# The queue of weight loads filled by homes, halves, quarters and laid-out rows; P's spread by two single-pass products and the first step's g ahead of the second half of P

## What was changed

Four things are changed.

- Loads of w1 and w2. The last group of turned tokens gets a buffer of its own (xT_last), and w1 of expert 7 is loaded in two halves, each as soon as the logits that read its half of xT are made. The second matrices of experts 4 to 7 are loaded in quarters instead of halves: the first quarters wait for the first quarter of the first layer's first pass over w1, and so on.
- Rows of w_in and w_out. Both are laid out on the host, so that each transfer reads 8 KB in one piece for each partition, where it read pieces of 2 KB.
- P's spread. The part of P is split into a rounded high half (ScalarE) and a low half (VectorE), and two products of type fp32r with a rounded 0/1 matrix take the place of one product of type f32. VectorE makes that matrix once, ahead of the experts' copies.
- Order. TensorE makes parts 0, 1 and 2 of P before the first spread, and part 3 before the first h; the spreads of parts 1 to 3 stand between and behind the first three h. ScalarE and VectorE follow: g of the first step comes ahead of the halves of P's parts 1 to 3.

```diff
@@ -143,6 +143,7 @@
         pall = place("pall", [P, 2], F32)
+        spreader = place("spreader", [P, P], F32R)
         lT = place("lT", [P, 2, P], F32)
@@ -158,6 +159,11 @@
         front = place("front", [P, DM], F32, mask_at)
+        xT_last = place("xT_last", [P, 4, P], F32, mask_at)
+
+        def turned(g, f):
+            return xT_last[:, f, :] if g == NG - 1 else xT[:, g % 2, f, :]
+
         cc4 = [place("cc40", [P, 4, 4, 32], F32, dd_at), place("cc41", [P, 4, 4, 32], F32, mask_at)]
@@ -173,7 +179,8 @@
         Pst = place("Pst", [P, FF], F32R, slabC[4] + 4 * FF)
-        Pp = place("Pp", [P, FF], F32, slabC[5])
+        Pp_high = place("Pp_high", [P, FF], F32R, slabC[5])
+        Pp_low = place("Pp_low", [P, FF], F32R, slabC[6])
@@ -241,7 +248,7 @@
         xg_spread = [sem(f"xg_spread{n}") for n in range(2)]
-        hidden_half_used = sem("hidden_half_used")
+        w1_part_used = sem("w1_part_used")
@@ -267,6 +274,7 @@
         sums_ready = sem("sums_ready")
+        spreader_ready, P_low_ready = sem("spreader_ready"), sem("P_low_ready")
         out_stored = [sem(f"out_stored{n}") for n in range(4)]
@@ -376,32 +384,28 @@
             load_w1(sp, 6, w1_each_loaded[6], w1s[6][:])
-            sp.wait_ge(logits_ready, NG)
-            load_w1(sp, 7, w1_each_loaded[7], w1s[7][:])
+            for half in range(2):
+                c = slice(2 * half, 2 * half + 2)
+                sp.wait_ge(logitsT_ready, NG - 2 + half)
+                sp.dma_start(w1s[7][:, c], w1[7].rearrange("(p c) f -> p c f", c=4)[:, c]).then_inc(w1_each_loaded[7], 16)
             sp.wait_ge(front_in_ready, 1)
...
-            def half_w2(e, half):
-                c = slice(4 * half, 4 * half + 4)
-                sp.dma_start(w2s[e][:, c], w2[e].rearrange("(p c) d -> p c d", c=8)[:, c]).then_inc(w2_half_loaded[half], 16)
-
-            sp.wait_ge(hidden_half_used, 1)
-            for e in range(4, NE):
-                half_w2(e, 0)
-            sp.wait_ge(hidden_ready, 1)
-            for e in range(4, NE):
-                half_w2(e, 1)
+            for part in range(4):
+                c = slice(2 * part, 2 * part + 2)
+                sp.wait_ge(*((w1_part_used, part + 1) if part < 3 else (hidden_ready, 1)))
+                for e in range(4, NE):
+                    sp.dma_start(w2s[e][:, c], w2[e].rearrange("(p c) d -> p c d", c=8)[:, c]
+                                 ).then_inc(w2_half_loaded[part // 2], 16)
             def load_win(n):
-                f = slice(512 * n, 512 * n + 512)
-                sp.dma_start(win[n][:], w_in.rearrange("(p c) f -> p c f", c=4)[:, :, f]).then_inc(win_loaded[n], 16)
+                sp.dma_start(win[n][:], w_in[n]).then_inc(win_loaded[n], 16)
...
             for n in range(4):
-                sp.dma_start(wout[:, 4 * n:4 * n + 4], w_out[512 * n:512 * n + 512].rearrange("(c p) d -> p c d", p=P)
-                             ).then_inc(wout_loaded[n], 16)
+                sp.dma_start(wout[:, 4 * n:4 * n + 4], w_out[:, 4 * n:4 * n + 4]).then_inc(wout_loaded[n], 16)
@@ -653,7 +657,7 @@
                 for f in range(4):
-                    mm = pe.matmul(logits_of(NT - 1, 1), xT[:, (NG - 1) % 2, f, 0:P], phi_sb[:, f, :],
+                    mm = pe.matmul(logits_of(NT - 1, 1), turned(NG - 1, f), phi_sb[:, f, :],
                                    start=(f == 0), stop=(f == 3))
@@ -722,7 +726,7 @@
                 for j in range(4 if g and half == 0 else 0):
-                    pe.wait_ge(w1_each_loaded[4 + j], 16)
+                    pe.wait_ge(w1_each_loaded[4 + j], 32 if j == 3 else 16)
                 for c in range(2 * half, 2 * half + 2):
@@ -731,8 +735,8 @@
                             mm.then_inc(hidden_ready, 1)
-                        elif g == 0 and n == 1 and c == 1:
-                            mm.then_inc(hidden_half_used, 1)
+                        elif g == 0 and n == 1:
+                            mm.then_inc(w1_part_used, 1)
@@ -751,7 +755,7 @@
                 else:
-                    pe.wait_ge(w2_half_loaded[half], 64)
+                    pe.wait_ge(w2_half_loaded[half], 128)
                 for c in range(4 * half, 4 * half + 4):
@@ -786,9 +790,10 @@
-                pe.wait_ge(P_parts_copied, n + 1)
-                pe.matmul(cols(SPREAD_BANK[n], 512), cst[:, C_SPREAD:C_SPREAD + P], Pp[:, 512 * n:512 * n + 512],
-                          start=True, stop=True).then_inc(P_ready, 1)
+                at_n = slice(512 * n, 512 * n + 512)
+                pe.wait_ge(P_low_ready, n + 1)
+                pe.matmul(cols(SPREAD_BANK[n], 512), spreader[:], Pp_high[:, at_n], start=True, stop=False)
+                pe.matmul(cols(SPREAD_BANK[n], 512), spreader[:], Pp_low[:, at_n], start=False, stop=True).then_inc(P_ready, 1)
@@ -820,7 +825,7 @@
                     if c == 0 and i == 1:
-                        pe.wait_ge(*((P_halves_ready, t + 1) if t < 3 else (P_parts_copied, 4)))
+                        pe.wait_ge(*((P_halves_ready, t + 1) if t < 3 else (P_low_ready, 4)))
                     o = cols(t, 512)
@@ -845,18 +850,25 @@
-            for n in range(4):
+            def part_P(n):
                 pe.wait_ge(win_loaded[n], 16)
...
                 mm.then_inc(P_parts_ready, 1)
-                if n:
-                    spread(n - 1)
-                if n == 2:
-                    pe.wait_ge(cT_ready, NG)
-                    for c in range(3):
-                        hidden(1, c, 512)
+
+            pe.wait_ge(spreader_ready, 1)
+            part_P(0)
+            part_P(1)
+            part_P(2)
+            spread(0)
+            part_P(3)
+            pe.wait_ge(cT_ready, NG)
+            hidden(1, 0, 512)
+            spread(1)
+            hidden(1, 1, 512)
+            spread(2)
+            hidden(1, 2, 512)
             spread(3)
@@ -920,9 +932,9 @@
                     act.wait_ge(xT_ready, 4 * g + f + 1)
-                    if g >= 2:
+                    if 2 <= g < NG - 1:
                         act.wait_ge(logitsT_ready, g - 1)
-                    nc.scalar.copy(xT[:, g % 2, f, 0:n], cols(f, n)).then_inc(xT_copied_act, 1)
+                    nc.scalar.copy(turned(g, f), cols(f, n)).then_inc(xT_copied_act, 1)
             for b, (first, last) in enumerate(BLOCKS):
@@ -962,7 +974,7 @@
                 act.wait_ge(P_parts_ready, n + 1)
-                nc.scalar.copy(Pp[:, 512 * n:512 * n + 512], cols(n, 512)).then_inc(P_parts_copied, 1)
+                nc.scalar.copy(Pp_high[:, 512 * n:512 * n + 512], cols(n, 512)).then_inc(P_parts_copied, 1)
@@ -979,12 +991,12 @@
             parts_P(1)
+            parts_P(2)
             high_P(0)
-            parts_P(2)
+            parts_P(3)
+            squares(1, 0, 512)
             high_P(1)
-            squares(1, 0, 512)
             squares(1, 1, 512)
-            parts_P(3)
             high_P(2)
@@ -1124,9 +1136,9 @@
                     dve.wait_ge(xT_ready, 4 * g + f + 1)
-                    if g >= 2:
+                    if 2 <= g < NG - 1:
                         dve.wait_ge(logitsT_ready, g - 1)
-                    nc.vector.tensor_copy(xT[:, g % 2, f, 0:n], cols(f, n)).then_inc(xT_copied_dve, 1)
+                    nc.vector.tensor_copy(turned(g, f), cols(f, n)).then_inc(xT_copied_dve, 1)
@@ -1195,6 +1207,8 @@
             dve.wait_ge(expert_scale_ready, 1)
+            nc.vector.tensor_copy(spreader[:], cst[:, C_SPREAD:C_SPREAD + P]).then_inc(spreader_ready, 1)
+
             def spread_c(q):
@@ -1247,6 +1261,11 @@
+            def low_parts(n):
+                dve.wait_ge(P_parts_copied, n + 1)
+                nc.vector.tensor_tensor(Pp_low[:, 512 * n:512 * n + 512], cols(n, 512),
+                                        Pp_high[:, 512 * n:512 * n + 512].bitcast(F32), ALU.subtract).then_inc(P_low_ready, 1)
+
             def max_P(n):
@@ -1269,10 +1288,14 @@
+            low_parts(0)
+            low_parts(1)
+            low_parts(2)
             halves_P(0)
-            halves_P(1)
+            low_parts(3)
             times_h(1, 0, 512)
             difference(1, 0, 512)
+            halves_P(1)
             halves_P(2)
@@ -1382,14 +1405,22 @@
+def weight_layout(w_in, w_out):
+
+    DM, FF = w_in.shape
+    return {"moe2_w_in": w_in.reshape(P, DM // P, 4, FF // 4).transpose(2, 0, 1, 3),
+            "moe2_w_out": w_out.reshape(FF // P, P, DM).transpose(1, 0, 2)}
+
+
 def kernel(**inputs):
...
     laid_out = attention_layout(*(np.asarray(inputs[n], np.float32) for n in ("q_l", "k_l", "v_l", "q_g", "k_g", "v_g")))
-    for name in ("moe_phi", "moe_w1", "moe_w2", "moe2_w_in", "moe2_w_out"):
+    for name in ("moe_phi", "moe_w1", "moe_w2"):
         laid_out[name] = inputs[name]
+    laid_out.update(weight_layout(np.asarray(inputs["moe2_w_in"], np.float32), np.asarray(inputs["moe2_w_out"], np.float32)))
     arrays, args = {}, []
```

More of the change, by code:

```diff
@@ L60, in program @@
     NE, _, FE = w1.shape
-    FF = w_in.shape[1]
+    FF = w_out.shape[1] * P
     SCALE = D ** -0.5
```

## The program it belongs to

```python
def _moe_ref(x, phi, w1, w2):            # x 2304x512, phi 512x32, w1 8x512x1024, w2 8x1024x512
    logits = x @ phi
    d = np.exp(logits - logits.max(0, keepdims=True))
    d /= d.sum(0, keepdims=True) + 1e-09
    slot_input = (d.T @ x).reshape(E, S_per_e, D)
    for e in range(E):
        slot_out[e] = np.maximum(slot_input[e] @ w1[e], 0.0) @ w2[e]
    c = np.exp(logits - logits.max(1, keepdims=True))
    c /= c.sum(1, keepdims=True) + 1e-09
    return c @ slot_out.reshape(n_slots, D)

def _moe2_ref(x, w_in, w_out):           # w_in 512x2048, w_out 2048x512
    h = x @ w_in
    return (h - np.tanh(h)) @ w_out
```

## Baseline

| what | value |
|---|---|
| time, median of 3 runs (lowest to highest) | 323.86 us (323.02 to 324.29) |
| time of the profiled execution | 323.24 us |
| its span in the profile | 321.3 us |
| mean granted TensorE clock | 0.999 of full speed |
| TensorE matmuls busy | 309.0 us (96%) |
| VectorE busy | 208.6 us (65%) |
| ScalarE busy | 139.2 us (43%) |
| GpSimd busy | 64.8 us (20%) |
| read from HBM | 64.41 MB |
| w_in: 4 transfers of 1024 KB, median from issue to landing | 16.9 us |
| w_out: 4 transfers of 1024 KB, the same | 14.6 us |
| w1 and w2: 12 transfers of 2048 KB, 8 of 1024 KB, the same | 10.5 us, 13.0 us |

### Its profile

One profiled execution on the slowest core, in us unless ns is written; L12 is line 12 of the kernel. 1 busy time (PEld: TensorE's weight loads), 2 busy tenths in 40 slices (PEclk: granted clock), 3 DMA queues, 4 the chain that ended last, 5 costly groups with the idle time before them and its releaser, 6 DMA issues.

```text
span 321.3 us, 7823 instructions
## 1 busy us (share of the span) xinstructions
PE 309.0 (96%) x2987; PEld 220.2 (69%) x2987; DVE 208.6 (65%) x434; ACT 139.2 (43%) x293; POOL 64.8 (20%) x62
## 2 busy tenths in 40 slices
PE   7899999999999999999989999999999999999994
PEld 4577777777777785333233888878888888888883
DVE  3888988988988366621235878476666656666672
ACT  1466656766666442011127654252225222533431
POOL 0533543434434001000003995000000000000000
PEclk9999999999999999999999999999999999999999
DMA  7999999999997796999999300030003000300202
GB/s 237 377 370 362 353 362 418 378 373 405 374 391 266 292 386 252 396 365 422 407 387 387 123 2 0 0 132 2 0 0 133 0 0 0 134 1 0 98 2 73
DMA packets 19664, 69.56 MB, mean 216 GB/s; under 512 B 4016, under 2 KB 5552, under 8 KB 16048
## 3 DMA queue, kind: packets, MB, share of 16 engines
q1 hardware_dynamic: 19632, 69.14, 57.3%
HBM read 64.41 MB, written 4.46 MB: 214 GB/s over the span
## 4 chain that ended last, share of the span: by engine, by line
PE 79%; DMA 8%; DVE 7%; issue 2%; SPq 2%; ACT 1%; DVEq 0%; POOL 0%; PEldq 0%
PE ps L826 20%; PE ps L829 20%; PE ps L533 6%; DMA w<-moe_w 6%; PE ps L578 5%; PE ps L803 5%; DVE sc L1070 3%; PE ps L570 3%; PE ps L549 3%; PE ps L589 3%; PE ps L524 2%; PE ps L543 2%; DMA cst<-consts 2%; SPq L386 2%; PE ps L564 2%
## 5 line engine op out<-in xcount | busy, mean ns | idle before, releaser
L829 PE MATMUL ps<-wlo,gg 128*128 128x512 f32 x204 | 80.5, 395 | 0.0
L826 PE MATMUL ps<-whi,gg 128*128 128x512 f32 x204 | 80.2, 393 | 0.0
L1258 DVE SCALAR_TENSOR_TENSOR nt<-uu,ps 128x512 f32<-128x512 f32 (+2 forms) x80 | 48.4, 608 | 47.8 <-ACT uu L977 47.5
L977 ACT ACTIVATE uu<-ps 128x512 f32<-128x512 f32 (+2 forms) x80 | 42.7, 537 | 83.4 <-PE ps L803 77.5
L440 POOL TENSOR_TENSOR sc<-sc,mx 128x640 f32<-128x640 f32 x32 | 40.2, 1255 | 54.0 <-DVE mx L1075 54.0
L1269 DVE TENSOR_TENSOR gg<-nt,ps 128x512 fp32r<-128x512 f32 (+2 forms) x80 | 47.9, 601 | 0.1
L826 PEld LDWEIGHTS ps<-whi,gg 128*128 128x128 f32 x204 | 38.4, 188 | 8.8
L829 PEld LDWEIGHTS ps<-wlo,gg 128*128 128x128 f32 x204 | 38.3, 188 | 8.0
L1070 DVE TENSOR_TENSOR sc<-ps,cst 128x640 f32<-128x640 f32 x32 | 26.2, 820 | 7.2 <-PE ps L533 3.7
L803 PE MATMUL ps<-cT,Pst 128*128 128x512 f32 (+2 forms) x80 | 29.2, 369 | 0.0
L578 PEld LDWEIGHTS ps<-vv,eT 128*64 128x64 f32 x512 | 18.7, 136 | 13.4 <-issue 11.0
(11 more groups left out here) (124 smaller groups left out, 378.1 us busy)
## 6 DMA issues: line engine op xcount, KB each, us to landing
w<-moe_w SPq DMA_DIRECT2D x12, 2048.0 KB, 10.5
vv<-v_t SPq DMA_DIRECT2D x8, 1170.0 KB, 7.3
w<-moe_w SPq DMA_DIRECT2D x8, 1024.0 KB, 13.0
kT<-k_t SPq DMA_DIRECT2D x16, 416.0 KB, 5.7
out<-oo SPq DMA_DIRECT2D x17, 256.0 KB, 2.2
qT<-q_t SPq DMA_DIRECT2D x16, 256.0 KB, 6.9
win<-moe_w_in SPq DMA_DIRECT2D x4, 1024.0 KB, 16.9
wout<-moe_w_out SPq DMA_DIRECT2D x4, 1024.0 KB, 14.6
```

Source lines behind the costliest of these rows:

```text
L826: pe.matmul(o, g, hi, start=(c == 0), stop=False)
L829: mm = pe.matmul(o, g, lo, start=False, stop=(c == NC - 1))
L977: nc.scalar.activation(uu[c % 2][:, 0:width], cols(h_bank(i, c), width), ACT.Square, scale=(1.0 / 3) ** 0.5).then_inc(square_ready, 1)
L1258: nc.vector.scalar_tensor_tensor(out=nt[c % 2][:, 0:width], in0=uu[c % 2][:, 0:width], scalar=1.0, in1=cols(h_bank(i, c), width), op0=ALU. ...
```

## Forecast, written ahead of the run

Bound: the stretch from experts to feed-forward, by waits for w2 and w_out, then g. Step 0 starts 2 us earlier, step 1 waits 0.8; about 1.1 us remain by step 3: 323.86 - 1.1 = 322.7 us, range 321.6 to 323.8.

## Measured

The edit hardly moved the run time (-0.39%).

Over 18 executions of each, the changed kernel has a median of 322.50 us (321.60 to 325.12) and the kernel before 324.15 us (322.87 to 330.32). The ratio is 0.9961, with a 95% interval of 0.9944 to 0.9978: 1.3 us faster, 0.7 to 1.8. Ratios and intervals in this document leave out the rare slow executions, here the one of the kernel before at 330.32 us; the two medians themselves lie 1.65 us apart. The profiled execution took 322.32 us, its span is 320.4 us.

A forecast was written before the change was run, and what follows sets the result against it.

The forecast's parts named there:

- The true releaser of the first product with w_out: First product with w_out, at 175.88 us: released by GpSimd's low half of w_out, ended at 175.67, not the profiled P half.
- The wait for w2 of 0.57 us: Second layer: TensorE waits 0.57 us for the last halves of w2 before its last 3.64 us; counted as gained.
- the queue's gain: Load queue: first quarters of w2 wait for half of the 3.69 us, so the stream starts 1.85 us earlier.
- The laid-out rows: Loads of w_in and w_out: from 387 to 419 GB/s, about 1.0 us over 5.2 MB to w_out's first quarter.
- the term for loads and rows together: w_out's landing: stream 1.85 us earlier plus about 1.0 us from rows; GpSimd ends near 172.8 instead of 175.67.
- The first g hardly moves, and the second stops TensorE: First steps: first g near 173.8, second 2.9 us later; TensorE starts step 0 2 us earlier, waits 0.8 before step 1.
- What the cheaper spread is worth: P's spread: its saving pays for VectorE's rounded low parts, about 0.7 us each, so the first g hardly moves.
- The way to a slower time: VectorE's four low parts, 2.8 us, all precede the first g and quarters move no faster than w_in did: near 325.1 us.

## Afterwards

### Why the prediction held in its sum, and where a step of it failed

The kernel went from a median of 324.15 to one of 322.50 us; the ratio of 0.9961 makes that 1.3 us, where 1.1 us had been forecast. The main cause is that the weights arrive earlier, by two of the four edits: the new loads of w1 and w2, and the laid-out rows of w_in and w_out. With these two and the part on P left as it was, the kernel took 322.37 us (ratio 0.9947), no more than with the whole change; with the part on P alone it took 325.21 us (1.0030). The laid-out rows alone gave 323.24 us (0.9985) and the new loads alone 323.00 us (0.9973), and neither is clear of no change. In the trace the stretch from the experts' first layer to the h of step 5 shrank from 48.19 to 46.75 us, in three pieces: 0.62 us ahead of the first product with w_in, mostly TensorE's wait for w2; 0.57 us of its wait for w_out; 0.25 us from P's spread and the new order. The last two repeat: from the first product with w_in to the h of step 5 it is 13.38 us before, 12.81 in both kernels with laid-out rows and the old P, and 12.56 in all three with the new P as well. The first does not.

- **The true releaser of the first product with w_out.** The prediction put it at GpSimd's low half of w_out, against the profile, which named a half of P. That held: with P's part changed alone, the first product with w_out was shown waiting 0.61 us for that operation, and with only the layout changed the stretch from P's first part to step 5 fell from 13.38 to 12.81 us.
- **The wait for w2 of 0.57 us.** It was to go, and in the profile of the whole change it did: from the first layer to the first part of P it is 34.19 us, where it was 34.81. With w1 of expert 7 in one piece again it was 34.81 us, with a wait of 0.41. But this wait changes from one profile to the next: it was none with P's part changed alone and the loads of before (34.30 us), and 1.72 us with the new loads and rows and the old P. So that the change took it away is likely by the times, and not shown by the traces.
- **The step that failed: the source and the size of the queue's gain.** The prediction let the first quarters of w2 bring the whole stream of weights 1.85 us forward, since they wait for less of the first layer. They are issued 1.71 us earlier. But with w2 loaded in halves and all the rest of the change in place, the kernel took 322.29 us (0.9943) and the stretch 46.74 us: the quarters bring nothing. In the kernel before, the queue was full just ahead of that point (419 GB/s at 132.5 to 135 us), so an earlier issue had no free time to fill; and where there was some, quarters moved about 370 GB/s, where halves moved 400 to 424 (137.5 to 145 us). What the prediction left out is the idle time of the queue at 122 to 127 us (43 GB/s at 122.5 to 125 us before), ahead of w1 of expert 7. Its two halves are issued 2.9 and 1.2 us earlier than the one piece was, counted from the first layer, and fill it (288 GB/s, and 347 at 125 to 127.5 us). With one piece instead, and w2 in quarters, the stretch was 0.62 us longer and the kernel took 322.91 us (0.9975, 0.9951 to 1.0000). That the quarters are not needed is shown; that the halves of w1 carry the queue's gain is the best reading, but that last time is not clear of the noise around the whole change's, and no run changed the loads of w1 alone.
- **Luck.** The queue's term came from the wrong edit. The change also held the right one, which the prediction gave nothing, so the sum stood on luck in part.
- **The laid-out rows.** They were to bring 387 GB/s up to 419 and 1.0 us; they brought 421 to 424 GB/s, and with the layout alone the halves of w_out ended 0.9 us earlier. In all, those halves ended 2.3 us earlier in the profile of the whole change, where the prediction had 2.9: the term for loads and rows together was mis-sized by 0.6 us. Another profile with the same loads and rows, and the old P, had them no earlier than before (44.06 against 43.98 us from the start of the first layer), so this size is that of one execution. In the whole change the missing 0.6 us did not matter, since g set the start by then. The Trainium skill, "DMA: Bandwidth & Descriptors", section "Specifications", gives 512 B and more as the smallest transfer for line rate. The trace differs: rows of 2 KB are above that, and still move 8% less than rows of 8 KB (387 against 421 GB/s).
- **The first g hardly moves, and the second stops TensorE.** Both held. Counted from the first product with w_in, the first g is ready 7.63 us later, where it was 7.76. The second comes 2.64 us after it (2.9 forecast). Counted from the start of the first layer, TensorE starts step 0 1.9 us earlier (2 forecast), and it waits about 0.5 us ahead of step 1 (0.8 forecast). That wait, mis-sized by 0.3 us, is why the trace has 1.44 us left behind the first steps and not 1.1.
- **What the cheaper spread is worth.** One spread took TensorE 1.06 us and takes 0.46 us now. The Trainium skill, "FP8 and Floating Point Precision", section "TensorE Precision Notes", counts four passes for true FP32. The trace agrees roughly: 1.06 us is 4.6 times the 0.23 us of a product of fp32r. The prediction had the old order of TensorE's work in no term, though with w_out early it would have been the next limit: with the layout alone g and w_out's halves were there at 175.36 and 175.69 us, and the first product with w_out waited until 176.31 for the old spreads and the next h. The new order takes that away, and VectorE's low parts and halves of P give most of it back: 0.25 us remain in the trace and none in the times.
- **The way to a slower time** named two things together. Four low parts of P, 0.69 us each, do stand ahead of the first g, but three of them run while TensorE makes the parts of P and ScalarE copies them, and the first g was no later. The quarters did move no faster than w_in had (370 against 387 GB/s, at first), and that alone cost nothing that the times show.

### What to carry to other kernels

When a load queue is kept full in order, look first for its idle time ahead of the stage. Here a home that could be filled one to three microseconds earlier lay there, and it is the likely source of the queue's gain; a finer cut of the loads behind it started earlier, moved slower and brought nothing. A wait that the profile puts on the engine that came last can hide one of nearly the same end; take away the suspected one alone and see whether the mark moves. Where two limits stand within half a microsecond, as here w_out's landing, the old spread and VectorE's g, undoing each part in the full change and timing it tells more than adding up its saved busy time. And a wait for a load that one profile shows may be absent from the next: what several profiles repeat is worth more.

### What the runs showed of the hardware

With the queue full, its rate differs with the length of the rows that a load reads: 385 to 388 GB/s at 2 KB, 403 to 419 at 4 KB once under way, 410 to 429 at 8 KB. The step from 2 to 8 KB, 387 to 421 GB/s for w_in, comes with the layout alone; the loads with rows of 4 KB are also the smaller ones (512 KB), and the two were not told apart. At 140 to 145 us three of the four kernels with quarters moved only 321 to 372 GB/s, while the queue's engine was still issuing them (to 144.7 us with the whole change); whether the issuing was the cause was not tried.

What comes ahead of the stage differs from one profile to the next. VectorE's first global result of the first batch, in the profiled executions of the kernel before and then of that with only P's part changed:

```profile
27.65 0.28 DVE L1089 TENSOR_SCALAR xg<-ps,rden 128x64 f32<-128x64 f32 x1
```

```profile
29.46 0.28 DVE L1100 TENSOR_SCALAR xg<-ps,rden 128x64 f32<-128x64 f32 x1
```

Over all eight kernels this mark lies between 27.27 and 29.46 us, though nothing that comes before it was changed in any of them, and seven of the eight then take the same 104.0 us to the first layer (with the whole change it was 104.5). The 2.2 us between the extremes are more than the whole change brings, so a difference of spans between two profiles says little here, and marks inside the stage say more. The landing of the weights varies too: with the queue of before untouched, w_out's first halves ended 43.98 us after the start of the first layer in one profile and 43.35 in another; with the new loads and laid-out rows it was 41.68 and 44.06. TensorE's wait for w2 was 0.57, 0.76 and none with the queue of before, and anything from none to 1.72 us with the new queue.
